# A fused attention and two-MLP kernel: the second chunk's two row units side by side, its factor test at the end, log step and scan joined

**Profile.** How to read it: one execution, slowest core, us unless ns; L and a number is a source line. 1 busy time by engine, 2 the same in 40 slices (tenths; PEclk the granted TensorE clock), 3 DMA queues, 4 the chain that set the end, 5 groups by cost and what they waited for, 6 DMA issues and landing times.

```text
span 1104.1 us, 15290 instructions
## 1 busy us (share of the span) xinstructions
PE 1066.7 (97%) x5770; PEld 927.0 (84%) x5770; DVE 508.4 (46%) x837; ACT 565.6 (51%) x842; POOL 1.6 (0%) x13
## 2 busy tenths in 40 slices
PE   6975999999999999999999999999999999999997
PEld 5864898888889888988988878888888888888886
DVE  5888765665665466463225334322222232322221
ACT  8767766666675676665347544223342342332212
POOL 0000000000000000000000000000000000000000
PEclk9987999999999999999999999999999999999999
DMA  6517427163552723443204220010100100100000
GB/s 242 179 37 187 151 43 196 43 158 120 97 151 66 186 90 79 120 83 94 65 28 129 72 88 27 1 58 1 56 1 0 57 0 0 57 0 0 29 1 31
DMA packets 59522, 83.49 MB, mean 76 GB/s; under 512 B 3920, under 2 KB 49488, under 8 KB 59472
## 3 DMA queue, kind: packets, MB, share of 16 engines
q1 hardware_dynamic: 59472, 82.84, 26.4%
HBM read 57.53 MB, written 25.29 MB: 75 GB/s over the span
## 4 chain that ended last, share of the span: by engine, by line
PE 94%; DVE 2%; ACT 2%; issue 0%; ACTq 0%; DMA 0%; DVEq 0%; SPq 0%
PE ps L1303 63%; PE ps L1498 14%; PE ps L1330 3%; PE ps L1348 3%; PE ps L1347 3%; PE ps L1351 2%; PE ps L1332 1%; PE ps L1434 1%; PE ps L1415 0%; PE ps L1401 0%; PE ps L1418 0%; DMA a<-in_a_first 0%; PE ps L1359 0%; PE ps L1360 0%; PE ps L1310 0%
## 5 line engine op out<-in xcount | busy, mean ns | idle before, releaser
L1124 DVE TENSOR_TENSOR act_b<-act_a,ps 128x512 f32<-128x512 f32 x72 | 49.5, 687 | 262.9 <-ACT act_a L752 262.8
L752 ACT ACTIVATE act_a<-ps 128x512 f32<-128x512 f32 x72 | 43.1, 598 | 243.3 <-PE ps L1303 243.2
L1093 DVE TENSOR_TENSOR act_lo<-act_b,act_hi 128x512 fp32r<-128x512 f32 x96 | 66.3, 691 | 159.9 <-ACT act_hi L705 158.2
L1303 PE MATMUL ps<-act_hi,wo_hi 128*128 128x512 f32 x288 | 118.1, 410 | 12.3 <-DVE act_lo L1093 11.6
L1303 PE MATMUL ps<-x_hi,wi_hi 128*128 128x512 f32 x288 | 115.2, 400 | 2.7 <-DVE x_lo L1083 2.7
L1303 PE MATMUL ps<-x_hi,wi_lo 128*128 128x512 f32 x288 | 114.1, 396 | 0.0
L1303 PE MATMUL ps<-x_lo,wi_hi 128*128 128x512 f32 x288 | 113.8, 395 | 0.0
L1303 PE MATMUL ps<-act_hi,wo_lo 128*128 128x512 f32 x288 | 113.0, 392 | 0.0
L1303 PE MATMUL ps<-act_lo,wo_hi 128*128 128x512 f32 x288 | 112.6, 391 | 0.0
L696 ACT ACTIVATE act_a<-ps 128x512 f32<-128x512 f32 x96 | 57.3, 596 | 96.1 <-PE ps L1303 95.1
L1498 PE MATMUL ps<-w_hi,act_lo 128*128 128x384 f32 x288 | 97.0, 337 | 0.0
(11 more groups left out here) (191 smaller groups left out, 2023.1 us busy)
## 6 DMA issues: line engine op xcount, KB each, us to landing
q_scr<-qst SPq DMA_DIRECT2D x20, 390.0 KB, 3.0
qring<-q_scr SPq DMA_DIRECT2D x40, 195.0 KB, 6.8
a<-in_a_rows SPq DMA_DIRECT2D x10, 768.0 KB, 5.5
qk<-in_qk_rows SPq DMA_DIRECT2D x10, 768.0 KB, 7.1
k_scr<-m SPq DMA_DIRECT2D x20, 384.0 KB, 3.1
kring<-k_scr SPq DMA_DIRECT2D x40, 192.0 KB, 7.6
vring<-in_v_rows SPq DMA_DIRECT2D x24, 192.0 KB, 5.9
x_dram<-xt SPq DMA_DIRECT2D x6, 768.0 KB, 3.8
```

Of the source, the lines that this page charges most:

```text
L752: act.activation(act_a[:], ps[:, ps_g + j % 2], ACT.Silu).then_inc(silu_done, 1)
L1093: dve.tensor_tensor(act_lo[:, j % 2], act_b[:, j % 2], f32(act_hi[:, j % 2]), ALU.subtract).then_inc(g_ready, 1)
L1124: dve.tensor_tensor(act_b[:, j % 2], act_a[:], ps[:, ps_v + j % 2], ALU.mult).then_inc(gated, 1)
L1303: done = pe.matmul(out_ap, w_, x_, start=flags[0] and i == 0, stop=flags[1] and i == n - 1)
```

**Timings so far.**

| | before |
|---|---|
| median of the runs | 1108.0 us |
| profiled execution | 1105.82 us, span 1104.1 us |
| TensorE matmul busy | 1066.7 us (97%) |
| VectorE busy | 508.4 us (46%) |
| ScalarE busy | 565.6 us (51%) |
| TensorE busy in 60 to 80, 80 to 90, 90 to 100 us | 14.01, 3.13, 4.62 us, granted clock 0.74, 0.88, 0.50 |
| VectorE busy in 40 to 60, 60 to 80 us | 17.82, 17.92 us |
| TensorE busy in 100 to 500 us | all of it, granted clock 0.93, then 1.00 |

**Computes.**

```python
def _attn_ref(q, k, v, a_re, a_im):
    mag = np.sqrt(a_re * a_re + a_im * a_im)
    scale = np.minimum(mag, 0.999) / (mag + 1e-06)
    a_re_n, a_im_n = (a_re * scale, a_im * scale)
    ...
    for t in range(S):
        ar, ai = (a_re_n[:, :, t, :, None], a_im_n[:, :, t, :, None])
        new_re = ar * S_re - ai * S_im
        new_im = ar * S_im + ai * S_re
        kv = np.einsum('bhd,bhe->bhde', k[:, :, t], v[:, :, t])
        S_re, S_im = (new_re + kv, new_im)
        y[:, :, t] = np.einsum('bhd,bhde->bhe', q[:, :, t], S_re)

def _moe_ref(x, w_in, w_out):
    h = x @ w_in
    r = np.maximum(h, 0.0)
    return ((r * r) @ w_out).astype(np.float32)

def _moe2_ref(x, w_gate, w_val, w_out, rms_g):
    xn = x / np.sqrt(np.mean(x * x, axis=-1, keepdims=True) + 1e-06) * rms_g
    g = xn @ w_gate
    silu = g * (1.0 / (1.0 + np.exp(-g)))
    return (silu * (xn @ w_val) @ w_out).astype(np.float32)
```

**Change tried.** Chunk 1's second unit gets a `t` of its own (in `xt`, free once chunk 0's last group is out), and its square, logs, inverse, damp, add, ratio, log and sum go into the prelude beside those of the first unit. The first unit's spread, angle, query, key, phase and turn, which stood in the prelude, go into slots 0 and 1 of `iteration(1)`, and what remains of the second into slots 1 to 5. The last two `x` splits of the prelude stand ahead of the first unit's ratio, log and sum. The factor test (`check`) of chunks 0 and 1 is dropped there; the raw factors are loaded again during iteration 5 and tested as |a_im| * COT_LEAST - a_re in its last four slots. The log step halves and clamps, and the subtraction of the damping is done by the scan itself. The places of all row steps, the attention slots, the order of the prelude and of its loads and of weight pieces are new, and the 18 warming matmuls at the start are gone.

```diff
-    ACT_AT_1 = [{"sine": 17},
-                {"square": 17, "logs": 17.25, "inverse": 17.5, "damp": 17.5, "spread": 18.5, "angle": 18.5, "sine": 20.5}]
-    DVE_AT_1 = [{"rows_q": 16, "rows_k": 16},
-                {"add": 16, "ratio": 16, "log": 16, "sum": 17.25, "check": 18, "query": 18.25, "key": 18.25, "phase": 18.5, "turn": 19.5, "rows_q": 20.5, "rows_k": 20.5}]
+    ACT_AT_1 = [{"spread": 16, "angle": 16, "sine": 17},
+                {"spread": 17, "angle": 17, "sine": 20.5}]
+    DVE_AT_1 = [{"phase": 16.25, "turn": 16.25, "query": 16.25, "key": 16.5, "rows_q": 17, "rows_k": 17},
+                {"phase": 17, "turn": 18, "query": 19.25, "key": 19.5, "rows_q": 20.5, "rows_k": 21.5}]
...
-              {"add": 12.5, "ratio": 14, "log": 14.5, "sum": 15.5, "check": 16.5, "query": 17.5, "key": 18.5, "phase": 18.5, "turn": 19.25, "rows_q": 20.5, "rows_k": 20.5}]
+              {"add": 14, "ratio": 18, "log": 19.25, "sum": 19.5, "check": 19.5, "query": 20, "key": 20, "phase": 20.5, "turn": 21.25, "rows_q": 22.25, "rows_k": 23.5}]
...
-    SK = [1, 4, 8, 9, 10, 11, 12, 13]
-    SK_1 = [4, 5, 6, 9, 10, 11, 12, 13]
-    SK_2 = [1, 2, 5, 8, 9, 11, 12, 13]
+    SK = [3, 4, 7, 9, 10, 11, 12, 13]
+    SK_1 = [5, 6, 7, 8, 9, 11, 12, 13]
+    SK_2 = [1, 3, 7, 9, 10, 11, 12, 13]
...
-    FIRST_AT = {3: 4, 4: 5, 5: 6, 6: 7, 7: 8, 8: 9}
+    FIRST_AT = {0: 4, 2: 5, 3: 6, 5: 7, 7: 8, 10: 9}
...
+        for i in range(2 * U):
+            sp.wait_ge(rows_ready, U * (CH - 1))
+            sp.dma_start(late(i).rearrange("p c w -> p (c w)"), a_rows[i // U, i % U]).then_inc(late_in[i], 16)
...
-            dve.tensor_scalar(t[:, 1], t[:, 1], LOG_MOST, None, ALU.min)
-            dve.drain()
-            dve.scalar_tensor_tensor(t[:, 1], t[:, 0], -2.0, t[:, 1], ALU.mult, ALU.add)
+            dve.tensor_scalar(t[:, 1], t[:, 1], LOG_MOST, 0.5, ALU.min, ALU.mult)
             dve.drain()
...
-                done = dve.tensor_tensor_scan(mu[:, 0, to], units[:], t[:, 1, to], since, ALU.mult, ALU.add)
+                done = dve.tensor_tensor_scan(mu[:, 0, to], t[:, 1, to], t[:, 0, to], since, ALU.add, ALU.subtract)
...
+    def dve_late(dve, i):
+
+        dve.wait_ge(late_folded, i + 1)
+        dve.tensor_tensor_reduce(late(i)[:, 0], late(i)[:, 1], late(i)[:, 0], 1.0, late_worst[:, 0:1], ALU.subtract, ALU.max, late_worst[:, 0:1])
+        dve.drain()
...
-        dve_split_x(dve, 0, 1)
-        split_lo(dve, 3)
-        dve_first_x(dve, 2)
         dve_mask(dve, 0, 7)
         dve_state_copy(dve, 5)
+        dve_first_x(dve, 2)
+        split_lo(dve, 2)
+        dve_split_x(dve, 0, 2)
         dve_first_carry(dve)
+        dve_state_copy(dve, 6)
+        dve_first_x(dve, 3)
+        dve_state_copy(dve, 7)
+        dve_split_x(dve, 0, 3)
+        dve_unit(dve, 1, 1, "add")
         dve_unit(dve, 1, 0, "ratio")
         dve_unit(dve, 1, 0, "log")
-        dve_split_x(dve, 0, 2)
         dve_unit(dve, 1, 0, "sum")
-        dve_state_copy(dve, 6)
-        dve_first_x(dve, 3)
-        dve_split_x(dve, 0, 3)
-        dve_unit(dve, 1, 0, "check")
-        dve_unit(dve, 1, 0, "query")
-        dve_unit(dve, 1, 0, "key")
-        dve_unit(dve, 1, 0, "phase")
-        dve_unit(dve, 1, 0, "turn")
-        dve_state_copy(dve, 7)
+        split_lo(dve, 3)
+        dve_unit(dve, 1, 1, "ratio")
+        dve_unit(dve, 1, 1, "log")
+        dve_unit(dve, 1, 1, "sum")
```

More of the change, by code:

```diff
@@ L20 @@
 COS_LEAST = 2.0 / 3.0
+COT_LEAST = COS_LEAST / math.sqrt(1.0 - COS_LEAST ** 2)
 TURN = 2.0 * math.pi
@@ L100, in fast_path @@
     ytok = new("ytok", [P, 2, M])
-    zeros, units = new("zeros", [P, P]), new("units", [P, P])
+    units = new("units", [P, P])
     w_in_at = at[0] = max(at[0], attention_at + 4 * 4 * J * N2 * P)
@@ L237, in fast_path @@
     ss_added = sem("ss_added")
+    keys_scaled, late_in, late_folded = sem("keys_scaled"), [sem(f"late_in{i}") for i in range(2 * U)], sem("late_folded")
     good_ready, good_ps, bad_ready = sem("good_ready"), sem("good_ps"), sem("bad_ready")
@@ L281, in split_lo @@
         eng.tensor_tensor(lo, staged(i), f32(hi), ALU.subtract).then_inc(w_lo, 1)
-    ACT_AT = [{"square": 5.5, "logs": 6, "inverse": 6.5, "damp": 6.5, "spread": 8.5, "angle": 9.5, "sine": 11.25},
-              {"square": 12.25, "logs": 13.25, "inverse": 14, "damp": 14.25, "spread": 17.5, "angle": 18.5, "sine": 20.5}]
-    DVE_AT = [{"add": 5.5, "ratio": 6.5, "log": 6.5, "sum": 7.25, "check": 8.5, "query": 8.5, "key": 8.5, "phase": 9.5, "turn": 10.5, "rows_q": 11.5, "rows_k": 13},
-              {"add": 12.5, "ratio": 14, "log": 14.5, "sum": 15.5, "check": 16.5, "query": 17.5, "key": 18.5, "phase": 18.5, "turn": 19.25, "rows_q": 20.5, "rows_k": 20.5}]
@@ L296, in fast_path @@
-    DVE_AT_2 = [{"add": 4.5, "ratio": 7, "log": 7.5, "sum": 8.25, "check": 9.5, "query": 9.5, "key": 9.5, "phase": 10.5, "turn": 11, "rows_q": 12, "rows_k": 13.5},
-                {"add": 13, "ratio": 14, "log": 15.5, "sum": 15.5, "check": 15.5, "query": 18.25, "key": 18.5, "phase": 18.5, "turn": 19.25, "rows_q": 20, "rows_k": 21.5}]
-    SK = [1, 4, 8, 9, 10, 11, 12, 13]
-    SK_1 = [4, 5, 6, 9, 10, 11, 12, 13]
-    SK_2 = [1, 2, 5, 8, 9, 11, 12, 13]
+    ACT_AT = [{"square": 7.25, "logs": 8, "inverse": 8.25, "damp": 8.25, "spread": 10, "angle": 10.25, "sine": 12.5},
+              {"square": 13.5, "logs": 15.5, "inverse": 17.25, "damp": 19, "spread": 20, "angle": 20.25, "sine": 22.5}]
@@ new lines, in fast_path @@
+    DVE_AT = [{"add": 7.5, "ratio": 8, "log": 8.25, "sum": 9.5, "check": 9.5, "query": 10, "key": 10.5, "phase": 11, "turn": 11.5, "rows_q": 12.5, "rows_k": 14.5},
+              {"add": 14, "ratio": 18, "log": 19.25, "sum": 19.5, "check": 19.5, "query": 20, "key": 20, "phase": 20.5, "turn": 21.25, "rows_q": 22.25, "rows_k": 23.5}]
[3 more added lines that the diff above has]
+                {"phase": 17, "turn": 18, "query": 19.25, "key": 19.5, "rows_q": 20.5, "rows_k": 21.5}]
@@ new lines, in fast_path @@
+    ACT_AT_2 = [{"square": 5.25, "logs": 6, "inverse": 6.25, "damp": 6.5, "spread": 7.5, "angle": 8.25, "sine": 9.5},
+                {"square": 11, "logs": 12, "inverse": 12.25, "damp": 12.5, "spread": 17.5, "angle": 18, "sine": 21}]
+    DVE_AT_2 = [{"add": 5.5, "ratio": 6.5, "log": 6.5, "sum": 6.5, "check": 6.5, "query": 7.5, "key": 7.5, "phase": 8.5, "turn": 9, "rows_q": 10.5, "rows_k": 13},
+                {"add": 11.5, "ratio": 13.5, "log": 14, "sum": 14.25, "check": 14.25, "query": 18.5, "key": 19.5, "phase": 19.5, "turn": 20, "rows_q": 21, "rows_k": 22}]
@@ L370, in first_k, with t_of, late @@
         return xt[:].rearrange("p j t -> p (j t)")[:, b % 2 * 2 * M:(b % 2 + 1) * 2 * M].rearrange("p (h x) -> p h x", h=H)
+    def t_of(n, u):
+        if isinstance(n, int) and (n, u) == (1, 1):
+            return xt[:].rearrange("p j t -> p (j t)").rearrange("p (c w) -> p c w", c=2)
+        return t[:]
+    def late(i):
+        return (a[:, 0], a[:, 1], qk[:], t[:])[i]
     def rows_stored(eng, stored, n, u):
@@ L387, in load_a @@
             sp.wait_ge(first_keys, UB * u + UB)
+            sp.wait_ge(first_queries, UB * u + UB)
         else:
@@ L442, in sp_half @@
         store_keys(sp, n, u)
-        if more:
+        soon = isinstance(n, int) and (n, u) == (1, 0)
+        if more and not soon:
             load_a(sp, n + 1, u)
@@ L446, in sp_half @@
             load_qk(sp, n, 1, U * (n - 1) + 1)
+            if soon:
+                load_a(sp, n + 1, u)
         elif more:
@@ L471, in _ @@
         load_first_a(sp, 1)
+        load_values(sp, 0, 0)
+        load_first_a(sp, 2)
+        load_first_a(sp, 3)
+        load_piece(sp, 0)
         load_first_qk(sp, 0)
-        load_first_a(sp, 2)
-        load_values(sp, 0, 0)
         load_first_qk(sp, 1)
-        load_values(sp, 0, 1)
         load_first_qk(sp, 2)
-        load_piece(sp, 0)
-        load_first_qk(sp, 3)
-        load_first_a(sp, 3)
         load_piece(sp, 1)
@@ L483, in _ @@
         load_piece(sp, 3)
+        load_values(sp, 0, 1)
         load_piece(sp, 4)
+        load_piece(sp, 5)
+        load_first_qk(sp, 3)
+        load_values(sp, 0, 2)
+        load_piece(sp, 6)
         load_a(sp, 1, 0)
-        load_piece(sp, 5)
-        load_piece(sp, 6)
+        sp.wait_ge(first_keys, UB)
+        load_qk(sp, 1, 0, 0)
         load_piece(sp, 7)
         load_piece(sp, 8)
-        load_values(sp, 0, 2)
-        sp.wait_ge(first_keys, UB)
-        load_qk(sp, 1, 0, 0)
+        load_values(sp, 0, 3)
         load_a(sp, 1, 1)
+        load_piece(sp, 9)
         sp.dma_start(gcol[:], g_cols).then_inc(gcol_in, 16)
-        load_values(sp, 0, 3)
-        load_piece(sp, 9)
         sp_half(sp, 1, 0, True)
@@ L558, in act_unit @@
     def act_unit(act, n, u, step):
-        i, mu = U * (n - 1) + u, m[u]
+        i, mu, t = U * (n - 1) + u, m[u], t_of(n, u)
+        first_rows = isinstance(n, int) and n == 1
         if step == "square":
             act.wait_ge(a_in[u], 16 * n)
```

(194 more changed lines are left out.)

26 lines of the change are left out of this document (8 added, 18 removed).

**Predicted.** The prediction took VectorE and the handing on of row steps to bound the first 100 us, and TensorE the rest. Its sum was 1108 - 10.5 (earlier second act_lo) + 2.5 (crowding) = 1100 us, range 1095 to 1106.

**Effect.** Run time went down by 0.84%.

The changed kernel takes 1099.8 us (median of 11 runs, 1097.1 to 1102.2), the kernel before 1105.9 us on the same chips (11 runs). The ratio of the paired runs is 0.9916, 95% interval 0.9893 to 0.9939, which is 7 to 12 us; the medians differ by 6.1 us, since some runs of the kernel before reach 1117 us. The profiled execution took 1102.2 us with a span of 1100.4 us; the kernel before has a span of 1104.1 us.

What follows compares the result with a forecast made beforehand.

Steps and rivals of the forecast that it cites:

- the net gain of 8 us: Prelude and first iteration: 10.5 us gained less 2.5 us lost to crowding, taking 1108 us to 1100 us.
- the change can only gain ahead of that: From 100 us on TensorE is busy throughout, so gains come only before 100 us; behind it the change can only lose.
- less vector work ahead of the first MLP: Prelude: 9 us of VectorE work comes later or goes, so iteration 1 starts near 63 us instead of 71.8.
- the missing warming matmuls: Prelude: without them the clock may be lower, costing a microsecond at most.
- The hole: Iteration 1, slot 2: the wait stays, with the second act_lo near 84 us, 10 to 11 us earlier.
- crowding: Iteration 1, slots 1 to 5: the second unit's phase, turn and rows cost TensorE 2 to 3 us.
- The way in which it could have become slower: Later rows and late loads make TensorE wait for the ring, 3 us in each of five iterations: 1113 us; slower 0.09.

**Why the time was forecast right and the reasons were wrong.**

The forecast was 1100 us (1095 to 1106) and the measured time 1099.8 us. That the number came out is luck: the net gain of 8 us forecast for the prelude and the first iteration did not come, and a gain of 6 us came from a stage that the prediction did not look at. The sum also set out from 1108.0 us, the median of three runs of the kernel before, where eleven runs later gave 1105.9 us; with that start it would have come to 1098 us.

**The main cause.** The gain comes from where the MLP tiles lie in SBUF, and among them it is the place of `xn_hi` and `xn_lo`, the moving operands of the gate and value matmuls, that counts. The change removed an unused 512-byte tile, which put the MLP tiles at multiples of 64 bytes instead of odd multiples of 32. The second MLP works in 72 slots, one for each hidden tile; a slot fell from 6.30 to 6.23 us and the whole second MLP from 457.2 to 451.4 us. Taking only that tile out of the kernel before gave 1100.1 us against 1106.6; putting it back into the changed kernel gave 1105.8 us against 1106.6 (ratio 0.9986, 0.9957 to 1.0015). Moving every MLP tile of the kernel before up by 32 bytes gave 1098.6 us. Moving the two xn tiles by 32 bytes, with what lies behind them moved by 64 and so at odd multiples of 32 as before, gave a slot of 6.22 us; moving only the gate and value weights by 32 bytes left it at 6.30.

What about that place counts is open. Counted within 256 bytes from the start of the attention tiles, the gate and value weights and xn lay as follows:

| kernel | weights | xn | slot |
|---|---|---|---|
| before; changed with the unused tile back | 0 | 224 | 6.30 us |
| changed, also with the warming matmuls back; before without the tile; before with all MLP tiles 32 bytes up | 0 | 0 | 6.23 us |
| before with xn 32 bytes up | 0 | 0 | 6.22 us |
| before with the weights 32 bytes up | 32 | 224 | 6.30 us |

The fast slot has xn both at a multiple of 64 (here even of 256) and at a whole multiple of 256 bytes from its weights, and no run separates the two. The first MLP speaks for the distance: its weights `wi` and its moving tiles `x` went together from 224 to 0 and an iteration stayed at 96.85 to 96.87 us, while with xn moved `x` lay 64 bytes further from `wi` and an iteration took 97.18 us. Other tiles had moved there too, so this is a hint. A run with weights and xn both at 32 would tell.

The Trainium skill, page "SBUF — State Buffer", section "Operand start alignment", asks that an operand start at a multiple of its element size and says that this is about legality, not speed. All places tried here obey it, and these runs show that a slot of one matmul stream took 1.2% longer in some of them (6.30 against 6.22 to 6.23 us).

**Step by step.** The prediction said that TensorE is busy throughout from 100 us on, so that "the change can only gain ahead of that". This step failed: a busy engine was taken for one whose pace is fixed, and 5.8 us were gained behind 640 us. A tile taken out of the allocation, one line of the diff, had no term in the sum.

The next step was that less vector work ahead of the first MLP would let its first iteration start 9 us earlier, near 63 us. That was wrong: it started at 73.85 us, and at 71.91 us with the unused tile put back into the changed kernel, against 71.78 us in the profiled execution of the kernel before. The work did leave VectorE, and it did shorten the tail: from the start of the last outputs group of chunk 0's attention to the first MLP matmul it took 7.4 us before, and with the tile put back 3.75 us. But that group itself came 3.75 us later. The prediction took VectorE for the only bound of the prelude, because it was nine tenths busy. TensorE was nearly full too: with the tile put back it was busy for 29.4 of the 30.4 us from 38.6 to 69 us. The timeline of TensorE before:

```profile
24.23 0.89 PE L1366 MATMUL ps<-a,turns 128*128 128x384 f32 x2
...
64.41 0.84 PE L1418 MATMUL ps<-vring,xt 128*96 128x48 f32 x8
```

and in the changed kernel with the tile put back:

```profile
35.46 1.63 PE L1411 MATMUL ps<-a,turns 128*128 128x384 f32 x2
36.88 1.92 PE L1446 MATMUL ps<-qring,kring 96*128 96x128 f32 x8
...
41.12 0.81 PE L1411 MATMUL ps<-a,turns 128*128 128x384 f32 x2
43.05 1.06 PE L1446 MATMUL ps<-qring,kring 96*128 96x128 f32 x8
...
68.16 0.84 PE L1463 MATMUL ps<-vring,xt 128*96 128x48 f32 x8
...
71.91 0.76 PE L1348 MATMUL ps<-x_hi,wi_hi 128*128 128x512 f32 x1 [1.47 <-DVE x_lo L1129]
```

The matmuls of the second run at half pace until 39 us (two of them in 1.63 us, later in 0.81); before, they ran at full pace from 24 us (0.89 us). From 28.8 to 38.6 us TensorE worked without a gap at half pace, which is 4.9 us of lost time by an estimate from these durations, against the 3.75 us that are to be explained. The prediction gave the missing warming matmuls "a microsecond at most". By this estimate the half pace cost more than that, but putting the 18 matmuls back did not help either (1101.0 us against 1099.8, start at 73.89 us), as the matmuls were at half pace again at 35 us. How much of the delay is pace and how much the new order of the prelude is not settled.

The comparison with 71.78 us also flatters the old order. In five profiled executions of kernels with the prelude of the kernel before, the first iteration started at 71.78, 73.08, 74.11, 78.24 and 83.14 us; in three with the new prelude at 71.91, 73.85 and 73.89. The latest of them, the kernel before with its weights moved, had a granted clock of 0.50 in 60 to 80 us:

```profile
83.14 0.77 PE L1303 MATMUL ps<-x_hi,wi_hi 128*128 128x512 f32 x1 [2.70 <-DVE x_lo L1083]
```

The times agree with this: of 56 runs of the kernel before 16 took more than 1111 us, and of the 10 of the changed kernel with the tile put back none. So the new prelude may avoid late starts that the medians do not show; with so few runs this is not shown.

The hole, TensorE's long wait in the first iteration for the second act_lo (the lo part of a hidden tile, made by VectorE), was nearly right in size. From the start of the iteration to that act_lo 21 to 22 us were forecast, and it took 20.5 (22.9 before). The 2 to 3 us that crowding was to cost behind it came true: new waits of 2.0 us for act_lo and 0.8 us for the ring of keys. They cancel the gain in the hole: with the unused tile put back, the first MLP ended at 640.25 us against 640.69.

The way in which it could have become slower, the ring not ready in every iteration because of later rows, did not occur: behind 200 us there is no such wait, an iteration takes 96.80 to 96.87 us after and 96.85 to 96.87 before, and iteration 5 with the late loads and the factor test is among them (479.96 to 576.77 us).

**What to carry to other kernels.**

When a kernel gains or loses some tenths of a per cent and TensorE was already busy all the time, compare milestones stage by stage before believing the story of the diff: the difference can sit in a stage that no line of it touches. A tile added or removed shifts every tile behind it, so test it alone, with a dummy of the same size put back. On a long matmul stream it is worth trying a pad of 32 bytes in front of the moving operand; here the one number in the allocation took the median from 1106.6 to 1098.6 us, of which the second MLP accounts for 5.8 us. Move it against its weights as well as with them, since these runs do not tell which of the two counts.

**What the runs showed of the hardware.**

- The place of fp32r moving operands mattered. The slot of 18 matmuls of 512 columns and 12 of 384 took 6.30 us in the three kernels with xn at an odd multiple of 32 bytes and 6.22 to 6.23 us in the five with xn at a multiple of 64. All of the fast ones also have xn at a multiple of 256 bytes from its weights. In the first MLP the same shift of all its tiles together changed nothing (96.85 and 96.87 us an iteration), though `x_hi` and `x_lo` moved in the same way, and a shift of `x` by 64 bytes against `wi` cost 0.33 us. So "multiples of 64" is no rule, the distance fits all of these runs and was not tested by itself, and what in the hardware makes the difference is open.
- TensorE's matmuls ran at half pace in the prelude (1.63 us for what takes 0.81) in an execution whose granted clock is given as 1.00 for 20 to 40 us, the changed kernel with the unused tile back. In the changed kernel itself the granted clock there was 0.69, and the half pace lasted until 44 us. In the first of these the granted clock did not tell at what pace the matmuls ran; their durations did.
- That pace goes with the scatter: the kernel before with and without its unused tile started the first iteration at 71.78 and 74.11 us, with granted clocks of 1.00 and 0.71 in 20 to 40 us and the same order of work. With the weights moved it started at 83.14 us, and the granted clock in 60 to 80 us was 0.50 against 0.74.
